# Row thresholds of attention's last steps on ScalarE instead of VectorE

## What was changed

In steps 10 to 15 ScalarE forms the threshold of a tile directly behind its exponential, as Identity(-1 * neg_max + (-tau)), and VectorE does not. A new column holds minus tau; VectorE writes it once at the start, and ScalarE waits for it once, ahead of attention. Steps 0 to 9 are as they were. The mask waits for the same two semaphores, s_exp and s_thresh.

```diff
+SCALAR_THRESH = tuple(range(LOAD_AT, PAIRS))
...
+        minus_tau = sb("minus_tau", [P, 1], F32)
...
+            def row_thresh(s, par, t):
+                i = par * TILES + t
+                act.activation(thresh[:, i:i + 1], neg_max[:, i:i + 1], ACT.Identity, bias=minus_tau[:, 0:1],
+                               scale=-1.0).then_inc(s_thresh, 1)
...
                         if what == "e" and has(at, 0):
                             exponential(s, par, t)
+                            if at in SCALAR_THRESH:
+                                row_thresh(s, par, t)
...
+            act.wait_ge(s_tau, 2)
             attention_steps(act, step)
...
             dve.wait_ge(s_tau, 1)
+            dve.tensor_scalar(minus_tau[:, :], tau_col[:, :], -1.0, None, ALU.mult).then_inc(s_tau, 1)
...
-                    if has(at, 0):
+                    if has(at, 0) and at not in SCALAR_THRESH:
                         row_thresh(s, par, t)
```

## What the kernel has to compute

```python
def _attn_ref(q, k, v, tau):                     # q, k, v: 4 x 8 x 576 x 64
    scale = 1.0 / np.sqrt(q.shape[-1])
    scores = scale * np.matmul(q, k.transpose(0, 1, 3, 2))
    thresh = np.max(scores, axis=-1, keepdims=True) - tau
    scores = np.where(scores >= thresh, scores, -1000000000.0)
    scores = scores - np.max(scores, axis=-1, keepdims=True)
    attn = np.exp(scores)
    attn = attn / (np.sum(attn, axis=-1, keepdims=True) + 1e-09)
    return np.matmul(attn, v).astype(np.float32)
...
# then x is laid out as 2304 tokens x 512, and two gated layers follow:
#   rms norm (first layer only), silu(x @ w_gate) * (x @ w_val) @ w_out, 512 -> 1536 -> 512
```

## The kernel as it stood

| what | before |
|---|---|
| median of 3 runs | 1162.63 us (1161.88 to 1163.61) |
| the profiled execution's own time | 1164.37 us |
| its span | 1162.5 us |
| busy share of the span: PE, DVE, ACT, POOL | 96%, 66%, 47%, 27% |
| 210 to 228 us: PE, DVE, ACT, POOL busy of 18 us | 17.62, 16.18, 13.92, 14.58 |
| 246 to 264 us: PE, DVE, ACT, POOL busy of 18 us | 17.85, 14.48, 13.54, 10.91 |
| thresholds on DVE | 144, of 202 to 224 ns each |
| exponentials on ACT, masks on DVE | 738 ns, 813 ns each (mean) |

### Profiler output for the unedited kernel

How to read it: one execution, slowest core, us unless ns; L and a number is a source line. 1 busy time by engine, 2 the same in 40 slices (tenths; PEclk the granted TensorE clock), 3 DMA queues, 4 the chain that set the end, 5 groups by cost and what they waited for, 6 DMA issues and landing times.

```text
span 1162.5 us, 18645 instructions
## 1 busy us (share of the span) xinstructions
PE 1120.5 (96%) x6572; PEld 986.9 (85%) x6572; DVE 763.8 (66%) x1572; ACT 550.8 (47%) x1024; POOL 316.3 (27%) x382
## 2 busy tenths in 40 slices
PE   4899999998999999999999999999999999999998
PEld 4777777766679989999999999989999999999997
DVE  6888888879777686455664455776857445554543
ACT  5788888776654443422243223544434222442222
POOL 4888887868533220001000000223200000000000
PEclk8999999999999999999999999999999999999999
DMA  6545547452386566944547542686575654555441
GB/s 132 139 121 127 122 106 192 109 116 52 102 325 238 183 253 246 353 163 161 207 183 297 178 176 85 240 328 238 206 289 216 246 196 175 209 187 221 163 146 54
DMA packets 80348, 217.40 MB, mean 187 GB/s; under 512 B 28560, under 2 KB 42896, under 8 KB 71056
## 3 DMA queue, kind: packets, MB, share of 16 engines
q1 hardware_dynamic: 77600, 215.80, 54.3%
q10 hardware_dynamic: 2672, 0.60, 0.3%
HBM read 149.33 MB, written 58.21 MB: 179 GB/s over the span
## 4 chain that ended last, share of the span: by engine, by line
PE 83%; DVE 7%; issue 4%; POOL 2%; ACT 2%; DMA 0%; SPq 0%; DVEq 0%; POOLq 0%; ACTq 0%
PE psum L746 14%; PE psum L748 14%; PE psum L747 14%; PE psum L642 6%; PE psum L671 6%; PE psum L807 4%; PE psum L808 4%; PE psum L805 4%; PE psum L695 4%; PE psum L791 4%; PE psum L792 4%; PE psum L793 4%; DVE probs L1229 2%; DVE h_raw L1310 1%; DVE neg_max L1214 1%
## 5 line engine op out<-in xcount | busy, mean ns | idle before, releaser
L746 PE MATMUL psum<-xs,w_ring 128*128 128x384 f32 x1008 | 341.5, 339 | 6.2 <-DVE two_sum L1310 2.8
L748 PE MATMUL psum<-xs,w_ring 128*128 128x384 f32 x1008 | 338.8, 336 | 0.0
L747 PE MATMUL psum<-xs,w_ring 128*128 128x384 f32 x1008 | 338.4, 336 | 0.0
L746 PEld LDWEIGHTS psum<-xs,w_ring 128*128 128x128 f32 x1008 | 189.2, 188 | 18.8 <-DVE h_raw L1310 5.2
L747 PEld LDWEIGHTS psum<-xs,w_ring 128*128 128x128 f32 x1008 | 189.4, 188 | 5.2
L748 PEld LDWEIGHTS psum<-xs,w_ring 128*128 128x128 f32 x1008 | 189.5, 188 | 0.0
L1066 ACT ACTIVATE h_hi<-h_raw 128x384 fp32r<-128x384 f32 x144 | 75.8, 527 | 215.7 <-DVE h_raw L1341 131.4
L642 PE MATMUL psum<-k_stack,q_stack 128*128 128x288 f32 (+2 forms) x672 | 120.6, 320 | 19.9 <-DVE probs L1229 10.8
L1214 DVE TENSOR_REDUCE neg_max<-psum 128x1 f32<-128x576 f32 x144 | 108.4, 753 | 28.4 <-PE psum L642 26.8
L1229 DVE SCALAR_TENSOR_TENSOR probs<-psum,thresh,probs 128x576 f32<-128x576 f32 x144 | 117.1, 813 | 14.3 <-ACT probs L916 13.1
L926 ACT ACTIVATE probs_t<-psum 128x512 f32<-128x512 f32 (+1 forms) x176 | 100.2, 570 | 52.2 <-PE psum L671 50.9
(11 more groups left out here) (99 smaller groups left out, 1757.3 us busy)
## 6 DMA issues: line engine op xcount, KB each, us to landing
w_ring<-w_parts SPq DMA_DIRECT2D x48, 1792.0 KB, 7.5
w_parts<-w_ring SPq DMA_DIRECT2D x24, 1792.0 KB, 8.3
wo_raw<-wo SPq DMA_DIRECT2D x36, 512.0 KB, 8.7
q_stack<-q_split SPq DMA_DIRECT2D x60, 144.0 KB, 2.5
k_raw<-kT SPq DMA_DIRECT2D x28, 288.0 KB, 4.7
w_raw<-wg SPq DMA_DIRECT2D x12, 512.0 KB, 4.4
w_raw<-wv SPq DMA_DIRECT2D x12, 512.0 KB, 4.4
y<-stage SPq DMA_DIRECT2D x3, 1536.0 KB, 6.3
```

The lines of the kernel that those rows point to most:

```text
L746: pe.matmul(dst, w_hi, x_hi, start=(fresh and k == 0), stop=False, skip_group_check=True)
L747: pe.matmul(dst, w_hi, x_lo, start=False, stop=False, skip_group_check=True)
L748: mm = pe.matmul(dst, w_lo, x_hi, start=False, stop=(k == 1), skip_group_check=True)
```

## Forecast, written ahead of the run

TensorE was taken to bound steps 10 to 13 and the rest of the kernel, VectorE steps 14 and 15. A gain of 2.3 less 0.8 is 1.5 us, say 1.2 kept: from 1162.6 to 1161.4 us, range 1158.8 to 1164.2.

## Measured

Slower: a run takes 1.2% more time than it did.

The changed kernel takes 1176.28 us (median of 4 runs, 1175.47 to 1178.34) against 1163.12 us before (median of 4: the three runs of the table before and the profiled one): a ratio of 1.0115, 95% interval 1.0083 to 1.0148. It is slower by 1.2%, outside the predicted range and on the other side of the kernel before.

A forecast was written before the change was run, and what follows sets the result against it.

The forecast's parts named there:

- the last term of the sum: Rest of the kernel after attention, bound by TensorE: moves up by most of the 1.5 us gain, say 1.2 us.
- An operation off VectorE: Steps 14 and 15, where VectorE sets the pace: each removed threshold saves 0.13 us, 2.3 us over some 18 tiles.
- ScalarE's small operation: Steps 14 and 15: the exponential ends well before its mask, so a small operation behind it costs nothing.
- The mask was to come 0.07 to 0.1 us later: Steps 10 to 13, TensorE setting the pace: paid at most 18 times, 1.3 to 1.8 us, about half expected, 0.8 us.
- The strongest way to a slower kernel: Steps 10 to 15: masks 0.15 us later, GpSimd pacing the last two; 36 tiles give 1168 us; chance of slower 0.12.

## Looking back

### Why the prediction was wrong

I forecast 1161.4 us, slightly faster, with a range of 1158.8 to 1164.2; the change took 1176.28 us against 1163.12 us. The main cause is not the moved thresholds but the new SBUF column that feeds them. It was allocated ahead of the layers' tiles: in the built programs xs, h_hi and h_lo start 32 bytes further, and the tiles of the weights that TensorE uses with them do not. With the column alone, unused and no instruction changed, the 3024 matmuls of 384 columns ran at a median pitch of 175 ns instead of 173 (the some 200 of them beside which no other engine and no DMA was at work at a mean of 176.1 instead of 173.0 ns), the layers took 871.4 us instead of 859.9 and the kernel 1174.75 us; with the whole change but minus tau kept in a spare column of an existing tile, the layers took 860.8 us and the kernel 1165.94 us.

Step by step:

- The step that failed is the last term of the sum: the rest of the kernel, bound by TensorE, only moves up by most of the gain. I took the layers as untouched because none of their instructions was; they grew by 12.0 us of the span's 14.0, at an unchanged granted clock of 1.00 and with no new wait. The start-to-start distance of the 3024 matmuls of 384 columns went from a median of 173 to 175 ns.
- An operation off VectorE was to be worth 0.13 us a tile in steps 14 and 15, 2.3 us in all. The size for a tile was right (mask to mask 2.05 us before, 1.93 us after), the sum was not: both steps together took 41.2 us before and after. The distances from mask to mask that shrank and those that grew come to 1.2 us each. In a tile where VectorE's two-input scaling met GpSimd's work, it ended 0.41 us after GpSimd's operation, before 0.40, and only took longer (1.14 us, in the same tile before 1.03). At the first tiles of step 14 and the last of step 15 the mask now waits for the threshold behind the exponential (0.66 us at the last tile). That ScalarE's small operation costs nothing there was thus wrong too.
- The mask was to come 0.07 to 0.1 us later in steps 10 to 13, 0.8 us in all. The direction was right and the size too small. ScalarE's threshold takes 0.29 us and not 0.18, starts 0.63 us after the exponential's start and so ends 0.18 us after its end; the mask started 0.28 us after the exponential instead of 0.03, in the median of 36. The two kernels with ScalarE's thresholds took 74.6 us for these steps; three with VectorE's thresholds took 72.0 to 72.3 (in three more profiles a DMA of keys came late, and these steps took 75.8 to 76.4 us), which makes 2.3 to 2.6 us in the traces.
- Left out: between the last mask and the first layer product both kernels with ScalarE's thresholds took 4.3 us, all with VectorE's 3.0. The granted clock of TensorE was 0.59 and 0.67 in the mean from 300 to 304 us in these two, with 0.50 from 301 to 304 us in the one and from 300 to 302.6 us in the other, and 1.00 from 296 to 308 us in the kernel before and in all the kernels with VectorE's thresholds. In this stretch of the kernel with the change and nothing moved, four transposes took 1.09 us together and eight products with v 2.14 us, where before they took 0.63 and 1.19 us: 1.4 us more, about the whole difference. Ahead of and between them TensorE had idled 1.20 and 0.97 us in wait for ScalarE's copies, and 1.02 and 0.79 us in the kernel before. What brought the clock down, no run isolates.

The windows of the changed kernel show the clock, in the third figure from the end of each row (length and busy of PE, PEld, DVE, ACT, POOL stand ahead of it):

```profile
296.00:300.00 4.00, 2.80 (x21) 1.45 (x20) 3.66 (x7) 3.96 (x8) 3.28 (x5) 1.00 0.01 2
300.00:304.00 4.00, 3.02 (x14) 1.49 (x12) 3.64 (x8) 2.33 (x6) 2.27 (x3) 0.59 0.39 83
304.00:308.00 4.00, 4.00 (x28) 3.29 (x28) 0.46 (x1) 2.91 (x5) 3.92 (x6) 0.98 0.38 85
```

Without the move of tiles, then, moving the thresholds is no gain: in the traces it costs about 2.4 us in steps 10 to 13, nothing in 14 and 15, and 1.3 us after them, and in the timed runs it is not clear of zero (medians 1165.94 and 1162.64 us, ratio 1.0010, interval 0.9985 to 1.0035). The strongest way to a slower kernel that I named, masks 0.15 us later on TensorE's path and GpSimd setting the pace, has a true part (masks 0.25 us later in steps 10 to 13), but it spoke of six steps, 54 tiles, and counted 36; its 1168 us were not reached by it, and the measured time came by another way.

### What to carry to other kernels

A diff of a kernel contains its allocations: here a new column of 4 bytes a partition moved every tile allocated behind it by 32, and that alone cost the layers 11.5 us, where the change was to gain 1.2. Put new small tiles in spare columns (tried here) or behind the matmul operands (not tried), and compare the per-instruction durations of untouched stages before arguing about the touched one; the control to run is the old kernel with the new allocation alone. And an operation that is taken off a busy engine was worth its time here only in tiles where that engine ended the wait: a tile of step 14 went from 2.05 to 1.93 us, and the one whose scaling ended behind GpSimd's operation from 2.47 to 2.50.

### What the runs showed of the hardware

In these kernels the pace of the layers' matmuls, each with a weight load of its own, changed with how the tiles that they stream lie against the tiles that their weights are loaded from. Moving xs by 32 bytes against w_ring took the median pitch at 384 columns from 173 to 175 ns, in each of the three kernels where that distance changed by 32 bytes; moving both together left 173. For matmuls beside which no other engine and no DMA was at work, the mean was 173.0 ns before and 176.1 with the column alone. Moving h_hi and h_lo against wo alone took three matmul groups of 512 columns from 394, 393 and 388 to 397, 396 and 394 ns, and another from 396 to 393, so one group sped up. The loss did not grow with the distance: in the traces 64 bytes cost the layers 7.2 us, 32 bytes 11.2 to 12.0 us.

Why the moved tiles slow these matmuls, no run shows. Whether the loss comes back at a fixed step of the address, and whether the placement of before is the best one, stays open, as no distance but 32 and 64 bytes was tried.
